# Attention and two expert layers on one core: where DMA issues stand among the waits of the issuing queue

## The edit

Five edits. SyncE and GpSimd now issue two of the four moves of every chunk each, and ScalarE and VectorE wait for both. In SyncE's list, slices of weights and chunk loads come ahead of moves: slice 4 of `w_in` ahead of the moves of chunk 1; slice 5 of it and the whole of chunk 4 ahead of those of chunk 2; slices 6 and 7 of `w_out` both in turn 4 of the loop, ahead of the keys of chunk 6 and of the moves of chunk 3 (before: slice 6 behind the moves of chunk 3, slice 7 behind those of chunk 4). VectorE scales the keys of chunks 3 to 6 right behind their scan, one step sooner. TensorE's 14 warm-up matmuls of 128 columns become 7 of 192 or 256 columns. Its six filler matmuls of 128 columns between pieces of attention become three of 256.

```diff
         def moved(s):
-            return ((s // 2 + 1) * MOVES - MOVES // 2) * Q if s >= 0 else 0
+            return (s // 2 + 1) * MOVES // 2 * Q if s >= 0 else 0
...
# SyncE, move_y
-                for half in range(1 if s < 2 else 2):
-                    rows = slice(half * HP, half * HP + HD)
-                    sp.dma_start(x_new[half * HD:(half + 1) * HD, s % 2, :, :],
-                                 y[rows, s % 2, 0:KD * P]).then_inc(y_moved[s % 2], Q)
-                    to = 2 * HD + half * HD // 3
-                    sp.dma_start(x_new[to:to + HD // 3, s % 2, :, :],
-                                 y[rows, s % 2, KD * P:W]).then_inc(y_moved[s % 2], Q)
+                rows, to = slice(0, HD), 2 * HD
+                sp.dma_start(x_new[0:HD, s % 2, :, :], y[rows, s % 2, 0:KD * P]).then_inc(y_moved[s % 2], Q)
+                sp.dma_start(x_new[to:to + HD // 3, s % 2, :, :], y[rows, s % 2, KD * P:W]).then_inc(y_moved[s % 2], Q)
...
             load_weights(0, 3)
+            load_weights(0, 4)
             move_y(1)
-            load_weights(0, 4)
             load_weights(1, 0)
             load_chunk(3)
             load_values(3)
+            load_weights(0, 5)
             load_weights(1, 1)
+            load_chunk(4)
             move_y(2)
-            load_weights(0, 5)
+            load_values(4)
             load_weights(1, 2)
-            load_chunk(4)
-            load_values(4)
...
                 if s + 2 < CHUNKS:
                     load_decays(s + 2)
                     load_queries(s + 2)
-
+                if s == EARLY + 1:
+                    load_weights(1, 6)
+                    load_weights(1, 7)
+
+                if s + 2 < CHUNKS:
                     load_keys(s + 2)
                 move_y(s - 1)
                 if s + 1 < CHUNKS:
                     load_values(s + 1)
                 if TURN <= s + 1 < CHUNKS:
                     load_turned(s + 1)
-                if s < 6:
-                    load_weights(1, s + 2)
...
# TensorE
             def idle(times):
                 for _ in range(times):
-                    pe.matmul(bank_t[:, 0:P], ident[:, :], ident[:, :], start=True, stop=True)
+                    pe.matmul(bank_t[:, 0:W // 2], ident[:, :], g_first[:, 0:2, :], start=True, stop=True)
...
-            places = [(bank, i * P) for bank in acc_ps[:2] for i in range(2)]
-            places += [(bank, PAIRS * (SUB + HD) - (i + 1) * P) for bank in (bank_a, bank_b, acc_ps[2], up_ps[0])
-                       for i in range(2)]
-            for i in range(WARM_UP):
-                bank, col = places[i % len(places)]
-                pe.matmul(bank[:, col:col + P], score[:, 0, 0:2, :], score[:, 0, 0:2, :], start=True, stop=True)
+            warm = score[:, :, :, :].rearrange("p h a t -> p (h a t)")
+            places = [(bank, slice(0, W // 2)) for bank in acc_ps[:2]]
+            places += [(bank, slice(PAIRS * SUB, PAIRS * (SUB + HD))) for bank in (bank_a, bank_b, acc_ps[2], up_ps[0])]
+            for bank, cols in places + places[:1]:
+                pe.matmul(bank[:, cols], warm[:, 0:P], warm[:, 0:cols.stop - cols.start], start=True, stop=True)
...
-            idle(4)
+            idle(2)
             att_decayed(0)
...
             rest(4)
-            idle(2)
+            idle(1)
...
# ScalarE and VectorE, att_y: both wait for both halves of the moves
                 wait(act, y_moved[s % 2], moved(s - 2))
+                wait(act, half_moved[s % 2], moved(s - 2))
...
# ScalarE, att_x
                 act.wait_ge(y_moved[s % 2], moved(s))
-                if s < 2:
-                    act.wait_ge(half_moved[s], MOVES // 2 * Q)
+                act.wait_ge(half_moved[s % 2], moved(s))
...
# VectorE
-            dve.memset(score[:, 0, 0:2, :], 1.0).then_inc(ones_set, 1)
+            dve.memset(score[:, 0, :, :], 1.0).then_inc(ones_set, 1)
...
                 if (s := chunk_at(it, SCAN, end=TURN)) is not None:
                     att_scan(s)
-                if (s := chunk_at(it, SCALE, end=TURN)) is not None:
                     att_scale_keys(s)
...
# GpSimd
             def move_y(s):
-                for odd in range(2):
-                    pool.wait_ge(y_ready[odd], s + 1)
+                wait(pool, xlo_ready, s - 1)
+                for half in range(2):
+                    pool.wait_ge(y_ready[half], s + 1)
                 rows, to = slice(HP, HP + HD), 2 * HD + HD // 3
-                pool.dma_start(x_new[HD:2 * HD, s, :, :], y[rows, s, 0:KD * P]).then_inc(half_moved[s], Q)
-                pool.dma_start(x_new[to:to + HD // 3, s, :, :], y[rows, s, KD * P:W]).then_inc(half_moved[s], Q)
+                pool.dma_start(x_new[HD:2 * HD, s % 2, :, :], y[rows, s % 2, 0:KD * P]).then_inc(half_moved[s % 2], Q)
+                pool.dma_start(x_new[to:to + HD // 3, s % 2, :, :],
+                               y[rows, s % 2, KD * P:W]).then_inc(half_moved[s % 2], Q)
...
-            for s in range(2):
+            for s in range(CHUNKS):
                 move_y(s)
```

More of the change, by code:

```diff
@@ L31 @@
 TILE = 4 * P
-WARM_UP = 14
 LAG = 3
@@ L818, in att_y @@
                 wait(dve, y_moved[s % 2], moved(s - 2))
+                wait(dve, half_moved[s % 2], moved(s - 2))
                 dve.tensor_copy(y_heads(s, 1), room_of(s).y[1][0:HP + HD, :, :]).then_inc(y_ready[1], 1)
```

## The program it belongs to

```python
for t in range(S):                       # per batch and head, 48 x 48 state
    state = alpha[:, :, t, :, None] * state + einsum('bhd,bhe->bhde', k[:, :, t], v[:, :, t])
    y[:, :, t] = einsum('bhd,bhde->bhe', q[:, :, t], state)
x = y as (3072, 384)
h = x @ w_in;  x = (h * tanh(softplus(h))) @ w_out       # w_in 384 x 2048, w_out 2048 x 384
h = maximum(x @ w2_in, 0);  out = (h * h) @ w2_out
```

## Where the time went without the edit

| | |
|---|---|
| time, median of 3 | 874.68 us (873.77 to 876.63) |
| profiled execution | 875.48 us, span 873.7 us, mean granted clock 0.994 |
| TensorE busy | 859.9 us (98% of the span) |
| weight loads of TensorE | 722.8 us (83%), beside the matmuls |
| VectorE busy | 396.5 us (45%) |
| ScalarE busy | 288.9 us (33%) |
| GpSimd busy | 4.7 us (1%) |
| chain that ended last | TensorE 94%, VectorE 2%, DMA 1%, issue 1%, SyncE's queue 1%, ScalarE 1% |

### One profiled run, no edit

How to read it: one execution, slowest core, us unless ns; L and a number is a source line. 1 busy time by engine, 2 the same in 40 slices (tenths; PEclk the granted TensorE clock), 3 DMA queues, 4 the chain that set the end, 5 groups by cost and what they waited for, 6 DMA issues and landing times.

```text
span 873.7 us, 16511 instructions
## 1 busy us (share of the span) xinstructions
PE 859.9 (98%) x6835; PEld 722.8 (83%) x6835; DVE 396.5 (45%) x726; ACT 288.9 (33%) x583; POOL 4.7 (1%) x18
## 2 busy tenths in 40 slices
PE   8998999999999999999999999999999999999998
PEld 6898998888888888888888888888888888888886
DVE  6787765554555544411343454333343343343232
ACT  3653332223223223323433433322322332332322
POOL 1000000000000000000000000000000000000000
PEclk9998999999999999999999999999999999999999
DMA  6853654334333332212411200200200200000000
GB/s 218 260 166 107 178 153 117 85 102 131 95 95 101 111 111 56 77 52 85 144 55 55 91 0 1 73 1 0 73 1 1 72 1 1 37 1 0 37 1 36
DMA packets 72554, 65.09 MB, mean 75 GB/s; under 512 B 40096, under 2 KB 58624, under 8 KB 72480
## 3 DMA queue, kind: packets, MB, share of 16 engines
q1 hardware_dynamic: 72352, 63.85, 24.6%
q0 software_dynamic: 128, 0.20, 0.1%
HBM read 45.41 MB, written 13.89 MB: 68 GB/s over the span
## 4 chain that ended last, share of the span: by engine, by line
PE 94%; DVE 2%; DMA 1%; issue 1%; SPq 1%; ACT 1%; DVEq 0%; ACTq 0%
PE acc_ps L541 44%; PE up_ps L519 15%; PE up_ps L520 14%; PE up_ps L521 14%; PE bank_t L475 1%; PE bank_a L427 1%; PE up_ps L493 1%; PE bank_a L444 1%; PE bank_t L493 1%; PE up_ps L558 1%; DVE qq L777 1%; DVE kk L753 1%; DMA stage<-w_in 0%; DMA stage<-w_out 0%; SPq L286 0%
## 5 line engine op out<-in xcount | busy, mean ns | idle before, releaser
L541 PE MATMUL acc_ps<-g_hi,wout_hi 128*128 128x512 f32 (+1 forms) x624 | 235.9, 378 | 0.1
L519 PE MATMUL up_ps<-x_hi,win_hi 128*128 128x512 f32 (+1 forms) x624 | 233.4, 374 | 0.0
L541 PE MATMUL acc_ps<-g_hi,wout_lo 128*128 128x512 f32 (+1 forms) x624 | 233.2, 374 | 0.0
L520 PE MATMUL up_ps<-x_lo,win_hi 128*128 128x512 f32 (+1 forms) x624 | 233.0, 373 | 0.0
L541 PE MATMUL acc_ps<-g_lo,wout_hi 128*128 128x512 f32 (+1 forms) x624 | 232.9, 373 | 0.0
L521 PE MATMUL up_ps<-x_hi,win_lo 128*128 128x512 f32 (+1 forms) x624 | 232.9, 373 | 0.0
L830 DVE TENSOR_TENSOR h<-h 128x512 f32<-128x512 f32 x96 | 66.4, 692 | 243.4 <-ACT h L667 243.4
L836 DVE TENSOR_TENSOR g_lo<-h,g_hi 128x512 fp32r<-128x512 f32 (+1 forms) x208 | 134.0, 644 | 86.6 <-ACT g_hi L662 86.4
L660 ACT ACTIVATE h<-up_ps 128x512 f32<-128x512 f32 (+1 forms) x112 | 60.1, 537 | 258.4 <-PE up_ps L521 255.8
L667 ACT ACTIVATE h<-up_ps 128x512 f32<-128x512 f32 x96 | 57.4, 598 | 262.9 <-PE up_ps L521 262.9
L541 PEld LDWEIGHTS acc_ps<-g_hi,wout_hi 128*128 128x128 f32 x624 | 117.8, 189 | 22.1 <-DVE wout_lo L852 0.3
(11 more groups left out here) (95 smaller groups left out, 536.3 us busy)
## 6 DMA issues: line engine op xcount, KB each, us to landing
att_in<-alpha SPq DMA_DIRECT2D x24, 258.5 KB, 3.0
att_in<-k SPq DMA_DIRECT2D x24, 256.0 KB, 3.8
att_in<-q SPq DMA_DIRECT2D x24, 256.0 KB, 3.2
stage<-w_in SPq DMA_DIRECT2D x16, 384.0 KB, 5.8
stage<-w_out SPq DMA_DIRECT2D x16, 384.0 KB, 3.3
att_in<-v SPq DMA_DIRECT2D x24, 192.0 KB, 2.7
att_in<-mid_dram SPq DMA_DIRECT2D x6, 768.0 KB, 5.5
turned_dram<-kk SPq DMA_DIRECT2D x17, 256.0 KB, 2.0
```

The costliest lines, as they stand in the source:

```text
L519: pe.matmul(bank, win_hi[:, c, w], x_hi[:, c, cols], start=(c == 0), stop=False)
L520: pe.matmul(bank, win_hi[:, c, w], x_lo[:, c, cols], start=False, stop=False)
L541: last = pe.matmul(acc_ps[c][:, wide], a, b, start=(m == 0 and i == 0), stop=(m == MT - 1 and i == 2))
```

## A guess before measuring

The prediction took TensorE, busy for 98% of the span, to bound the kernel. Earlier slices 6.1 us plus other key waits 1.5 us made 7.6 us off 874.7 us, so 867.1 us, range 863.5 to 871.0.

## On the chip

Change in run time: -1.0%.

The changed kernel takes 865.19 us (median, 864.79 to 866.29), the kernel before 874.22 us measured beside it; the ratio is 0.9897, with a 95% interval of 0.9876 to 0.9917. That is 9.0 us less. The profiled execution has a span of 863.1 us against 873.7 us, TensorE is busy for 99% of it, and the mean granted clock is 1.000 against 0.994.

The account below looks back on a forecast made before the run.

Parts of the forecast that it names:

- The late slice: First tile, 72 us: issuing the last out-weights slice above ten us sooner removes 3.45 us idle and 2.65 us half clock, 6.1 us.
- The other waits for keys: Three waits for scaled keys, 1.53, 1.02 and 0.33 us, 2.9 us together, go; part returns as other VectorE waits; 1.5 us counted.
- The warm-up and filler matmuls: TensorE's new warm-up and filler matmuls have about the old column count, so they change nothing.
- Moves on GpSimd: The moves on GpSimd have four steps of slack before their chunk is read, so they change nothing.
- The feared other side: GpSimd's moves land late or hold up VectorE: some 0.3 us lost in each of 20 chunks, clock falls, 878 us; slower 0.04.

## Review

### Why the forecast time was right and its account was not

The forecast was 867.1 us, 7.6 us off, and 9.0 us came off (865.19 us). Its direction and size hold, but two of its steps are wrong and a third is too small. That the sum came out within 1.4 us is luck: 6.1 us were booked to earlier slices, which gave 2.7 us alone, and 1.5 us and nothing to earlier keys and to the start, which were worth 4.5 and 3.3 us in the changed kernel.

**The main cause is the place of the key scaling in VectorE's order.** VectorE now multiplies a chunk's keys right behind their scan, ahead of the weight splits of that step. Before, the keys of chunk 6 stood behind a split of a `w_out` slice (a piece of the first layer's output weights) that arrived late, and TensorE stood behind the keys for 3.45 us. VectorE's timeline in the kernel before shows the order: the split of the slice first, the multiplied keys 1.93 us later.

```profile
72.74 0.56 DVE L852 TENSOR_TENSOR wout_lo<-stage,wout_hi 128x384 fp32r<-128x384 f32 x1 [2.61 <-ACT wout_hi L635]
...
74.67 0.68 DVE L766 TENSOR_TENSOR att_in<-att_in,kk 128x512 f32<-128x512 f32 x1
```

With this one edit alone on the kernel before, 4.9 us came off (ratio 0.9944, 0.9922 to 0.9966; 3.4 us by the medians), and the keys of chunk 6 were turned without a wait though the slice was issued at 69.28 us, as late as ever; TensorE stopped later, 2.00 us for the split of the slice itself. With it alone taken out of the changed kernel, waits of 1.52, 0.92, 0.33 and 0.77 us for keys came back, and 4.5 us with them. With only the slices of `w_out` put back late instead, timed on the same chip, the changed kernel was 2.8 us faster than that (866.45 for 869.23 us).

**The second cause is the start.** With the old warm-up and filler matmuls TensorE pauses for 1.5 to 2.0 us at about 14 us, for nothing that the profile shows; the pause stands in all four traces with the old ones (1.76, 1.84, 2.03 and 1.49 us) and in none of the six with the new ones. Putting the old ones back into the changed kernel cost 3.3 us, of which the traced execution shows some 1.2 us at the start; the rest is a lower clock in some executions and a later wait of 1.57 us whose link to the edit isn't shown. With the key edit and this one together, and no other, 7.3 of the 9.0 us came off.

Point by point:

- *The late slice costs 3.45 us of idle TensorE and 2.65 us of half clock, and moving it ahead in SyncE's list gives 6.1 us.* This step failed. The chain was read rightly: the slice stood in SyncE's list behind the moves of chunk 4's output, landed at 72.2 us, and TensorE came back at half clock. But the price was booked to one link of it, and it was read from an execution that lost more to the clock than most: its mean clock was 0.994, where 18 of 37 others had 0.996 and eight had 0.998. With the slices alone moved ahead the wait fell to 0.76 us and the half clock behind it went, but only 2.7 us came off (0.9969, 0.9954 to 0.9984); with them alone put back into the changed kernel it took only 1.8 us more (0.9918). VectorE's order was a second place where the same chain could be cut, and the change cuts it there too: with the slice late and the keys early in the changed kernel, ScalarE waited 2.73 us for the slice, and TensorE did not wait for keys.
- *The other waits for keys are 2.9 us, of which 1.5 us comes off, since a full VectorE gives the rest back elsewhere.* The direction was right and the size was not: with the slices early and the keys late the changed kernel had 3.54 us of waits for keys, four in all, and took 4.5 us more. VectorE is nearly full (9.61 of 10 us busy from 40 to 50 us in the changed kernel), but TensorE doesn't need its results in the order in which VectorE made them. With scaling one step sooner the waits left between 30 and 70 us are 0.33 and 0.28 us. What VectorE gives up in exchange are splits and scans that are wanted steps later.
- *The warm-up and filler matmuls change nothing, having about the old column count.* This step failed. They have about the same columns and 20 fewer matmuls for TensorE by the profile's count (6,815 for 6,835), and the pause at 14 us went. The edit is worth 3.3 us in the changed kernel, and nothing alone. The prediction never looked at the stretch from 14 to 20 us, where TensorE was busy for 0.24 of the first 2 us and its clock was 0.57 behind them.
- *Moves on GpSimd (half of the DMAs that bring a chunk's output to the layout of the layer's input) cost and give nothing.* This isn't settled. With SyncE issuing them again the changed kernel took 866.56 us (ratio 0.9915, 0.9892 to 0.9938), 1.6 us more, with intervals that overlap. A wait of 0.7 us for turned keys, which SyncE also loads, stands only in that trace of the two. The feared other side, moves that land late, did not come: their median from issue to landing is 2.1 to 2.3 us on GpSimd and 2.4 to 2.5 us on SyncE.

**Gains here don't add.** Alone, keys, slices and warm-up give 4.9, 2.7 and 0.0 us. Taken out one at a time they cost 4.5, 1.8 and 3.3 us. Slices and keys cut the same chain, so the second adds less: with every edit but the warm-up the kernel was 5.7 us faster (0.9935), little more than with the keys alone. The warm-up's lead of 2.8 us was there in the trace when it was made alone, but then TensorE ran into the same late slice and waited 4.21 us for 3.45 us, and 1.25 us of the lead was left. On top of the keys the warm-up brought 2.4 us (7.3 for 4.9).

**The clock.** Behind the wait of 3.45 us TensorE's granted clock was 0.50 for some 5 us, the lower of its two levels (1.2 for 2.4 GHz), and behind the pause at 14 us it was 0.57 between 16 and 20 us. In the changed kernel it is 1.00 in both places. The Trainium skill, TensorE: Matmul & The Clock Gate, "HAM oscillation — how this bites in real kernels", tells of the same thing in a loop, where a wait for a DMA sends the array back to the lower clock and the price is half of the throttled time. The trace of the kernel before agrees: at 0.50 nine matmuls of 128x256 took 1.92 us of the chain, where the same nine had taken 1.07 us at full clock. By the mean clock, a usual execution of the kernel before (0.996, over a span of 873 us) lost up to 3.5 us to it, which is an estimate, and the changed kernel nothing; so up to 3.5 of the 9.0 us are clock and not waiting. The lower clock doesn't follow every pause of about that size: with the old warm-up in the changed kernel the profiled execution paused 1.49 us and stayed at 1.00 (867.31 us), while three other executions of the same kernel had a mean clock of 0.996 and took 869.94 to 871.11 us.

Two things stay open. Why the new warm-up and filler matmuls remove the pause at 14 us is not shown. They are fewer and wider, and VectorE fills more of their input, and no run parts these; an instruction fetch lands at 13 to 14 us with and without the pause, so its time alone doesn't tell them apart. And the last 1.7 us between the two edits and the whole change (0.9917 and 0.9897) can't be divided among slices, list order and GpSimd, since the intervals overlap. The trace with only the two edits still has a wait of 1.58 us for the split of the late slice and one of 1.09 us for turned keys, and the changed kernel's has neither.

### What to carry to other kernels

When a long chain of waits ends in TensorE, list every place where it can be cut, above all the order of work on the engine in the middle, and test each alone and each taken out: two cuts of one chain don't add. On an engine that is full, ask which result the bottleneck wants next and make that first; being full is no sign that order won't help. Before pricing a wait from one trace, look at whether that execution is a usual one. And read the start of the trace in slices of two microseconds before writing "no effect" for anything that changes there.

### What the runs showed of the hardware that was not expected

- TensorE stood still for 1.49 to 2.03 us with no wait that the profile shows, at the same place in four kernels; in the six with 20 fewer, wider warm-up and filler matmuls it didn't. Smaller such pauses stand in other places, 0.54 us at 62.69 us and 0.81 us at 64.08 us.
- A lead of 2.80 us early in a kernel shrank to 1.25 us at the next late transfer, and nothing of it showed in the time: ratio 1.000 (0.9987 to 1.0013).
- The granted clock fell behind idle times of about 2 us: 1.76 us of pause, then 0.57 over the next 4 us; a wait of 2.00 us at 74 us, then 0.50 between 76 and 78 us. Behind 1.49 us and 1.58 us it stayed at 1.00 in the traced executions.
- On one chip the kernel before took 872.31 us in one execution, at a mean clock of 0.998, and 876.88 us in another, at 0.992.
- A move of 72 KB issued by GpSimd landed as fast as one of SyncE (medians of 24: 2.1 and 2.4 us), and kept GpSimd busy for 0.52 us.
